# Attention, a gated MoE and a token/channel MLP in one kernel: queue order, shorter keys, the last pair's banks, the divided weight wait, and the first pair's early turns

### What does this kernel compute?

```python
def attn(q, k, v):                     # 4 batches, 8 heads, 576 positions, 64 wide, f32
    scores = q @ k.T / sqrt(64)
    scores = where(pos[:, None] // 64 >= pos[None, :] // 64, scores, -1e9)   # causal by blocks of 64
    attn = exp(scores - max(scores, -1))
    return attn / (sum(attn, -1) + 1e-9) @ v

def moe(x):                            # 4 x 576 x 512
    x_prev = x shifted by one position
    xk = mu_k * x + (1 - mu_k) * x_prev
    xr = mu_r * x + (1 - mu_r) * x_prev
    v = relu(xk @ w_k) ** 2 @ w_v      # 512 -> 1024 -> 512
    return sigmoid(xr @ w_r) * v

def moe2(x):                           # tokens 576 -> 256 -> 576, channels 512 -> 1536 -> 512
    u = x + (relu(x.T @ w_tok1) @ w_tok2).T
    return u + relu(u @ w_ch1) @ w_ch2

return moe2(moe(attn(q, k, v)))
```

### What was edited?

- The keys come in 1024 columns instead of 1152: both orders of the two heads, the second without its last two blocks. The first pair's keys come in four transfers instead of three. mu_k and mu_r come with the identity in one transfer.
- In the queue, each pair's next values and queries are issued before its inverses go out instead of after; the first pair's scaling of the second pair's queries goes from VectorE to GpSimd.
- The first pair turns the groups SMALL, THREES, FOURS (chunks 0 to 5) before the second pair's six scores and INVERSE, EIGHTS, SEVENS, SIXES after them, in banks of its own.
- The last pair turns SMALL, EIGHTS, SIXES, SEVENS after the first three groups, in banks 2, 7, 1 and 0.
- The MoE starts after all weight pieces but the last, and waits for the last before its second product.

```diff
@@ -51,6 +51,7 @@
 CTILES = -(-B * S // CT)
 CLAST = B * S - (CTILES - 1) * CT
 NB = S // BLOCK
+SHORT = S - 2 * BLOCK
 WARM = 13
 
 
@@ -71,14 +72,16 @@
           tuple((7, b) for b in range(4)), tuple((6, b) for b in range(4)),
           ((0, 0), (1, 0), (2, 0), (2, 1)), tuple((8, b) for b in range(4)))
 PIECES = ((),) + tuple((n,) for n in range(12)) + ((12, 13), (14, 15), ())
-TURNED_BANK = (4, 3, 5, 5, 4, 3, 7)
+TURNED_BANK, LAST_BANK, FIRST_BANK = (4, 3, 5, 5, 4, 3, 7), (4, 3, 5, 0, 1, 2, 7), (4, 5, 3, 4, 5, 7, 7)
 THREES, FOURS, INVERSE, SEVENS, SIXES, SMALL, EIGHTS = range(7)
 FRONT = (THREES, FOURS, SMALL)
+LAST_TURNS = (SMALL, EIGHTS, SIXES, SEVENS)
+FIRST_TURNS = (SMALL, THREES, FOURS, INVERSE, EIGHTS, SEVENS, SIXES)
 GROUP_OF = (SMALL, SMALL, SMALL, THREES, FOURS, FOURS, SIXES, SEVENS, EIGHTS)
 BY_ACT, BY_DVE = (THREES, FOURS, INVERSE, SIXES, SEVENS), (SMALL, EIGHTS)
 
 
-def program(nc, qT, kT, v, mu_k, mu_r, w_kr, w_v, w_t1, w_t2, w_c1, w_c2, const, out):
+def program(nc, qT, kT, v, w_kr, w_v, w_t1, w_t2, w_c1, w_c2, const, out):
     with ExitStack() as ctx:
         base = (nc.sbuf_base + 31) // 32 * 32
         ctx.enter_context(nc.sbuf_tensor("arena", [P, 212800 // 4], F32))
...
@@ -257,6 +261,10 @@
             return place_in(it, s, j, FIRST_EXPS, EXPS)
 
         def turn_count(it, s, g):
+            if isinstance(it, int) and it * 2 + s == 0:
+                return FIRST_TURNS.index(g)
+            if isinstance(it, int) and it * 2 + s == PAIRS - 1 and g > INVERSE:
+                return it * 14 + 7 * s + 3 + LAST_TURNS.index(g)
             return it * 14 + 7 * s + g
 
         def scores_of(s, j):
@@ -270,9 +278,14 @@
         def kept_by_dve(it, s, g):
             return it * 4 + 2 * s + BY_DVE.index(g) + 1
 
-        def turned_and_place(g):
-
-            bank = PS[:, TURNED_BANK[g], :]
+        def turned_bank_of(it, s, g):
+
+            pair = it * 2 + s if isinstance(it, int) else None
+            return {0: FIRST_BANK, PAIRS - 1: LAST_BANK}.get(pair, TURNED_BANK)[g]
+
+        def turned_and_place(it, s, g):
+
+            bank = PS[:, turned_bank_of(it, s, g), :]
             if g == SMALL:
                 return bank, PT[:, 0:4 * P]
             if g == FOURS:
@@ -305,14 +318,14 @@
                 pair = it * 2 + s
                 if later(it):
                     sp.wait_ge(s_ready, pair * 9 - 9)
-                sp.dma_start(KR[:, s, :, :], kT[pair]).then_inc(k_in[s], 16)
+                sp.dma_start(KR[:, s, :], kT[pair]).then_inc(k_in[s], 16)
 
             def queries(it, s):
                 pair = it * 2 + s
                 if later(it - 1):
                     sp.wait_ge(q_kept, pair - 3)
                 elif later(it):
-                    sp.wait_ge(first_q, 3 + s)
+                    sp.wait_ge(second_q if s else first_q, 1 if s else 3)
                 sp.dma_start(QR[:, s, :, :], qT[pair]).then_inc(q_in[s], 16)
 
             def values(it, s):
@@ -351,33 +364,31 @@
                 ws = slice(n * size, n * size + size)
                 sp.dma_start(raw[:, ws], w[:, ws]).then_inc(landed, 16)
 
-            sp.dma_start(KR[:, 0, :, 0:4 * BLOCK], kT[0][:, :, 0:4 * BLOCK]).then_inc(first_key, 16)
+            sp.dma_start(KR[:, 0, 0:4 * BLOCK], kT[0][:, 0:4 * BLOCK]).then_inc(first_key, 16)
             sp.dma_start(QR[:, 0, EARLY, :], qT[0][:, EARLY, :]).then_inc(first_query, 16)
-            sp.dma_start(KR[:, 0, :, 4 * BLOCK:6 * BLOCK], kT[0][:, :, 4 * BLOCK:6 * BLOCK]).then_inc(second_key, 16)
+            sp.dma_start(KR[:, 0, S:S + 6 * BLOCK], kT[0][:, S:S + 6 * BLOCK]).then_inc(second_key, 16)
             sp.dma_start(QR[:, 0, MIDDLE, :], qT[0][:, MIDDLE, :]).then_inc(second_query, 16)
-            sp.dma_start(KR[:, 0, :, 6 * BLOCK:S], kT[0][:, :, 6 * BLOCK:S]).then_inc(k_in[0], 16)
+            sp.dma_start(KR[:, 0, 4 * BLOCK:S], kT[0][:, 4 * BLOCK:S]).then_inc(k_in[0], 16)
+            sp.dma_start(KR[:, 0, S + 6 * BLOCK:S + SHORT], kT[0][:, S + 6 * BLOCK:S + SHORT]).then_inc(last_key, 16)
             sp.dma_start(QR[:, 0, LATE, :], qT[0][:, LATE, :]).then_inc(q_in[0], 16)
             queries(0, 1)
             keys(0, 1)
-            sp.dma_start(IDF[:, :], const).then_inc(const_in, 16)
+            sp.dma_start(CONST[:, :], const).then_inc(const_in, 16)
             values(0, 0)
             queries(1, 0)
+            keys(1, 0)
             queries(1, 1)
-            keys(1, 0)
             for n in range(PAIRS):
-                inverses_out(*divmod(n, 2))
                 if n + 1 < PAIRS:
                     values(*divmod(n + 1, 2))
                 if n + 4 < PAIRS:
                     queries(*divmod(n + 4, 2))
+                inverses_out(*divmod(n, 2))
                 inverses_in(*divmod(n, 2))
                 for i in PIECES[n]:
                     weights(i)
                 if n + 3 < PAIRS:
                     keys(*divmod(n + 3, 2))
-                if n == 3:
-                    sp.dma_start(MU[:, 0, :], mu_k.rearrange("(c p) -> p c", p=P), allow_slow_non_contiguous=True).then_inc(mu_in, 16)
-                    sp.dma_start(MU[:, 1, :], mu_r.rearrange("(c p) -> p c", p=P), allow_slow_non_contiguous=True).then_inc(mu_in, 16)
 
 
             sp.wait_ge(tok_zero, 2)
@@ -467,7 +478,7 @@
                 elif j == 3:
                     pe.wait_ge(k_in[s], it * 16 + 16)
                     if pair == 1:
-                        pe.wait_ge(first_q, 4)
+                        pe.wait_ge(second_q, 1)
                     else:
                         pe.wait_ge(q_kept, pair - 1)
                 elif j == 4 and pair == 0:
@@ -475,6 +486,7 @@
                     pe.wait_ge(first_q, 2)
                 elif j == 6 and pair == 0:
                     pe.wait_ge(k_in[0], 16)
+                    pe.wait_ge(last_key, 16)
                     pe.wait_ge(first_q, 3)
 
                 if j in (3, 4, 5) and pair:
@@ -485,7 +497,9 @@
                     pe.wait_ge(exp_done, raised(it, s, 3) + E_FREE)
                 elif j == 8:
                     pe.wait_ge(exp_done, raised(it, s, 5) + E_FREE)
-                    if pair:
+                    if pair == 1:
+                        pe.wait_ge(pt_act, kept_by_act(0, 0, INVERSE))
+                    elif pair:
                         pe.wait_ge(pt_dve, kept_by_dve(*prior, SMALL))
                 elif j == 7:
                     pe.wait_ge(exp_done, raised(it, s, 4) + E_FREE)
@@ -494,36 +508,42 @@
                     swapped = SWAPPED[j + c]
                     for h in range(2):
                         rows = slice(DH, P) if h != swapped else slice(0, DH)
+                        keys = KR[rows, s, (0 if swapped else S) + lo:(0 if swapped else S) + hi]
                         last = nc.tensor.matmul(PS[DH * h:DH * h + DH, bank + c, at0:at0 + hi - lo], QS[rows, s, j + c, :],
-                                                KR[rows, s, swapped, lo:hi], start=True, stop=True)
+                                                keys, start=True, stop=True)
                 last.then_inc(s_ready, 1)
 
             def turn(it, s, g):
 
                 pair = it * 2 + s
                 prior = divmod(pair - 1, 2)
-                if g == THREES:
-                    pe.wait_ge(exp_done, raised(it, s, 5 if pair else 8) + E_FREE)
-                    if pair:
-                        pe.wait_ge(pt_act, kept_by_act(*prior, SIXES))
+                if pair == 0:
+                    pe.wait_ge(exp_done, {SMALL: 4, THREES: 6, FOURS: 6}.get(g, 9) + E_FREE)
+                    if g == INVERSE:
+                        pe.wait_ge(rinv_done, 1)
+                    elif g == SEVENS:
+                        pe.wait_ge(pt_act, kept_by_act(0, 0, THREES))
+                    elif g == SIXES:
+                        pe.wait_ge(pt_act, kept_by_act(0, 0, FOURS))
+                    elif g == EIGHTS:
+                        pe.wait_ge(pt_dve, kept_by_dve(0, 0, SMALL))
+                elif g == THREES:
+                    pe.wait_ge(exp_done, raised(it, s, 5) + E_FREE)
+                    pe.wait_ge(pt_act, kept_by_act(*prior, SEVENS if pair == 1 else SIXES))
                 elif g == FOURS:
                     pe.wait_ge(exp_done, raised(it, s, 8) + E_FREE)
                 elif g == INVERSE:
                     pe.wait_ge(rinv_done, pair + 1)
-                    if pair:
-                        pe.wait_ge(pt_act, kept_by_act(*prior, SEVENS))
-                elif g == SEVENS:
-                    pe.wait_ge(exp_done, raised(it, s, 7) + E_FREE)
-                    pe.wait_ge(pt_act, kept_by_act(it, s, INVERSE))
-                elif g == SIXES:
-                    pe.wait_ge(pt_act, kept_by_act(it, s, THREES))
-                elif g == SMALL:
-                    pe.wait_ge(pt_act, kept_by_act(it, s, FOURS))
+                    pe.wait_ge(pt_act, kept_by_act(*prior, SEVENS))
+                elif g in (SEVENS, SIXES, SMALL):
```

(65 more changed lines are left out.)

### What does the profiler show before the change?

One profiled execution on the slowest core, in us unless ns is written; L12 is line 12 of the kernel. 1 busy time (PEld: TensorE's weight loads), 2 busy tenths in 40 slices (PEclk: granted clock), 3 DMA queues, 4 the chain that ended last, 5 costly groups with the idle time before them and its releaser, 6 DMA issues.

```text
span 754.5 us, 12514 instructions
## 1 busy us (share of the span) xinstructions
PE 745.1 (99%) x4618; PEld 630.1 (84%) x4618; DVE 352.7 (47%) x706; ACT 232.5 (31%) x569; POOL 208.7 (28%) x170
## 2 busy tenths in 40 slices
PE   7999999999999999999999999999999999999998
PEld 5777777798988989898988898888888888888898
DVE  4776788755646465565676734212230330222030
ACT  5887888833232323323113011200200110020020
POOL 0344455663434344444360098000000000000000
PEclk9999999999999999999999999999999999999999
DMA  6576766430202001020227460001000100100010
GB/s 204 181 214 202 215 212 199 137 110 1 42 0 35 7 13 30 0 42 0 42 83 228 92 223 2 1 0 56 0 0 0 56 0 0 56 0 0 0 56 29
DMA packets 67573, 52.22 MB, mean 69 GB/s; under 512 B 41808, under 2 KB 54480, under 8 KB 67024
## 3 DMA queue, kind: packets, MB, share of 16 engines
q1 hardware_dynamic: 67536, 51.73, 23.5%
HBM read 42.21 MB, written 9.51 MB: 69 GB/s over the span
## 4 chain that ended last, share of the span: by engine, by line
PE 95%; DMA 1%; DVE 1%; SPq 1%; issue 1%; ACT 0%; DVEq 0%; ACTq 0%
PE PS L456 79%; PE PS L526 6%; PE PS L497 5%; PE PS L543 3%; PE PS L558 3%; DMA SPREAD<-inverse 1%; DVE UL L941 0%; PE PS L581 0%; SPq L323 0%; ACT PR L1015 0%; SPq L316 0%; DVE NMAX L718 0%; ACT PT L1025 0%; SPq L343 0%; SPq L322 0%
## 5 line engine op out<-in xcount | busy, mean ns | idle before, releaser
L1109 ACT ACTIVATE HH<-PS 128x512 fp32r<-128x512 f32 (+1 forms) x60 | 33.3, 555 | 250.0 <-PE PS L456 250.0
L456 PE MATMUL PS<-UH,C_HI 128*128 128x512 f32 (+1 forms) x240 | 88.5, 369 | 0.1
L456 PE MATMUL PS<-UH,C_LO 128*128 128x512 f32 (+1 forms) x240 | 88.4, 368 | 0.0
L456 PE MATMUL PS<-HH,C_LO 128*128 128x512 f32 (+1 forms) x240 | 88.4, 368 | 0.0
L456 PE MATMUL PS<-UL,C_HI 128*128 128x512 f32 (+1 forms) x240 | 88.4, 368 | 0.0
L456 PE MATMUL PS<-HH,C_HI 128*128 128x512 f32 (+1 forms) x240 | 88.4, 368 | 0.0
L1015 ACT ACTIVATE PR<-PS,NMAX 128x256 f32<-128x256 f32 (+3 forms) x144 | 74.9, 533 | 14.8 <-DVE NMAX L718 13.1
L980 DVE SCALAR_TENSOR_TENSOR HL_FRONT<-PS,HH 128x512 fp32r<-128x512 f32 (+1 forms) x50 | 31.9, 638 | 92.4 <-ACT HH L1109 92.4
L456 PE MATMUL PS<-HL_FRONT,C_HI 128*128 128x512 f32 (+1 forms) x200 | 73.7, 368 | 0.0
L1119 POOL TENSOR_TENSOR K2L<-RB,K2H 128x384 fp32r<-128x384 f32 x48 | 49.2, 1025 | 77.6 <-ACT K2H L1069 77.6
L718 DVE TENSOR_REDUCE NMAX<-PS 128x1 f32<-128x256 f32 (+3 forms) x144 | 61.8, 484 | 16.8 <-PE PS L497 16.2
(11 more groups left out here) (102 smaller groups left out, 1425.3 us busy)
## 6 DMA issues: line engine op xcount, KB each, us to landing
KR<-in_kT SPq DMA_DIRECT2D x15, 576.0 KB, 5.8
C_RAW<-in_w_c SPq DMA_DIRECT2D x4, 1536.0 KB, 10.2
QR<-in_qT SPq DMA_DIRECT2D x15, 320.0 KB, 3.8
SPREAD<-inverse SPq DMA_DIRECT2D x32, 144.0 KB, 3.4
VB<-in_v SPq DMA_DIRECT2D x16, 256.0 KB, 2.7
out<-XU SPq DMA_DIRECT2D x4, 1024.0 KB, 3.9
xt<-TURNED SPq DMA_DIRECT2D x60, 64.0 KB, 2.0
WKR_RAW<-in_w_kr SPq DMA_DIRECT2D x8, 384.0 KB, 4.7
```

The source lines that it names most:

```text
L456: last = nc.tensor.matmul(o, a, b, start=start and i == 0, stop=stop and i == n - 1)
L1109: nc.scalar.activation(HH[:, f, 0:width], PS[:, f % 3, 0:width], ACT.Relu).then_inc(h_hi, 1)
```

### How long did it take before?

| what | value |
|---|---|
| timed runs | 753.93 us (753.37 to 755.84), 3 runs |
| the profiled execution | 756.28 us, span 754.5 us |
| TensorE (PE) busy | 745.1 us, 99% |
| VectorE (DVE) busy | 352.7 us, 47% |
| ScalarE (ACT) busy | 232.5 us, 31% |
| GpSimd (POOL) busy | 208.7 us, 28% |
| mean granted TensorE clock | 0.998 of full |
| chain that ended last | PE 95%, DMA 1%, DVE 1%, SP queue 1%, issue 1% |
| first MoE matmul starts at | 154.88 us |

### What happened to the run time?

The kernel now needs 0.73% less time.

The kernel after takes 750.91 us, the median of 14 runs (749.9 to 753.6), beside 756.84 us for 14 runs of the kernel before (753.37 to 760.18): a ratio of 0.9927, 95% interval 0.9911 to 0.9944, or 5.5 us less by that ratio (the two medians lie 5.9 us apart). Measured a second time, beside 17 new runs of the kernel before, it gave 0.9931 (0.9911 to 0.9951). The forecast difference was 5.2 us, a ratio of 0.9931. The forecast time of 748.7 us is 2.2 us low, because the three runs of before that were known then (753.93 us) lie at the low end of the 14; the first three of the runs after gave 752.6 to 753.6 us, above the forecast range, and their median of 752.93 us is only 1.0 us under those three runs of before. The eleven later runs of each differ by 7.2 us (757.98 and 750.81). What set the first three apart is not known.

The account below looks back on a forecast made before the run. TensorE was taken to bound the kernel, so only its waits and low clock could be won. First pair 2.9, middle pairs 1.0 and last pair 1.3 sum to 5.2 us: 753.9 - 5.2 = 748.7 us, range 747.0 to 751.0.

Parts of the forecast that it names:

- the hole of 1.93 us: First pair: TensorE waits 1.93 us for the last two exponentials before turning any block; twelve blocks were to fill it.
- the 1.7 us of clock loss: First pair: granted clock of 0.51 and 0.64 in two 2 us windows costs 1.7 us; most was expected to go.
- ScalarE's limit: First pair: ScalarE's exponentials of the second pair become the limit before its front product, cutting 3.6 us at most to 2.9.
- off the path: Shorter keys and the moved scaling save DMA and VectorE time that does not set the kernel's time; no gain counted.
- a danger of the new transfers: First pair: the extra key transfer and the identity land late, TensorE idles longer at low clock; part of a 757 us case.
- both waits, 1.0 us: Middle pairs: TensorE's waits for the scaled front product, 1.0 us in two pairs, vanish with values and queries issued before inverses.
- 0.9 and 0.4 us of waits: Last pair: own banks remove 0.9 us waiting for ScalarE's copies, small blocks turned first remove 0.4 us for VectorE's copy.
- its term: First pair: the gain taken for filling TensorE's wait and avoiding most of the clock loss, 2.9 us.

### Why the forecast came close in sum and was wrong in its parts

The main cause of the measured 5.5 us (ratio 0.9927) is TensorE's idle and slow time at the two ends of attention; a smaller part, with an uncertainty as large as itself, is the inverses' return in the middle. With the inverses' round trip taken out of both kernels, so that no middle pair waits, one takes 0.9958 and the other 0.9909 of the time of the kernel before: 0.49%, 3.7 us (some 1.8 us either way), is the first and the last pair. At full clock these two kernels are 2.5 us apart (752.33 and 749.88 us); the rest comes from the low clock of the first pair, which the first of them had in three of seven runs, 2.1 us longer than its others, and the second in none of five. What is left, 3.2 us of waiting for the return in the kernel before against about 1.5 in the one after, is the middle pairs, about 1.7 us.

- *TensorE bounds the kernel, and only its waits and its low clock can be won.* Right. In all ten profiles the time from the first MoE matmul to the end stayed at 599.6 to 599.7 us, and a middle step without a wait at 8.75 us; every difference lay in the waits and the clock of attention.
- *First pair: the hole of 1.93 us is filled, most of the 1.7 us of clock loss goes too, and ScalarE limits the gain to 2.9 us.* The first two are right, the size and the limit are not. In the profile the first front product starts at 17.16 instead of 20.62 us, 3.46 us sooner, at full granted clock throughout, where it was 0.51 and 0.64 in two windows of 2 us before. But the low clock of before was taken from one execution, and 30 of 63 timed runs of that kernel show none of it. With the new queue order alone, which leaves the first pair's work as it was, the profile had the clock at 1.00 and the front product at 18.50 us; against that the change gives 1.34 us. The 3.7 us of both ends less the last pair's 1.58 leave some 2.1 us for the first, between the two cases. ScalarE's limit was not seen: in the profile after, TensorE waits for ScalarE once in attention, 0.99 us in the first pair's own scores, and not before a front product.
- *Shorter keys and the moved scaling are off the path, worth nothing.* This step failed. The early turns need the identity sooner, and with the early turns on the old key transfers TensorE waited 0.9 and 2.0 us for it (it landed 6.2 and 6.5 us after its issue at 5.55 us); in the kernel after it is issued at 4.98 us, lands after 4.8 us, and the wait is gone. The forecast named this as a danger of the new transfers, with the wrong sign: they carry fewer bytes and take it away. Against a first pair at full clock, the second pair's first turn came 0.2 to 0.5 us sooner with the early turns on the old keys (20.86 and 21.18 instead of 21.36 us) and 1.3 to 1.6 us with the whole change (20.03 and 19.78). In timed runs the early turns and the new queue order on the old keys took 754.54 us and the whole change 750.70 on the same chip, all at full clock. Of these 3.8 us the last pair explains 1.1 to 1.6 and the earlier start 1.2 to 1.4; where the other 0.8 to 1.5 us lie is open. The shorter keys, their split and the moved scaling were not tried by themselves, so that their share is found by subtraction only.
- *Middle pairs: both waits, 1.0 us, vanish, since queries no longer stand between the inverses and their spread.* This step failed. The queries then stand in front of the inverses instead. In the kernel before with this order alone, the way out grew from 2.3 to 2.9 us, the way back fell from 5.5 to 4.1, and the return as a whole only from 7.8 to 7.1 us; a wait of 0.7 us stayed. In the same change TensorE gets its head start, which takes time away from the return: with the early turns alone the delay of the middle pairs rose from 1.64 to 4.70 us, and the ratio was 0.9995. In the profile after, the wait is 2.2 us in three pairs and the delay 3.32 us, so in the profiles the term of 1.0 us came out as a loss of 1.7 us. The timed runs are kinder: the order by itself gives 0.1%, which its interval does not tell from nothing, but putting the old order back into the kernel after raises its ratio from 0.9927 to 0.9961, 2.5 us. That the middle pairs gained about 1.7 us in timed runs, more than forecast, does not bear out the mechanism: no profile of the change shows the waits gone.
- *Last pair: 0.9 and 0.4 us of waits go, and the divided weight wait keeps them.* Right, a little more than forecast. The stretch from the last pair's first turn to the MoE fell from 7.32 to 5.74 us, 1.58 us; it was 5.74 us again with this part alone, and the MoE did not pay it back. In timed runs at the same clock this part alone gave 1.1 us.
- *The time of 748.7 us.* The base was off: the three runs of before that were known (753.93 us) were among its fastest, and over 14 runs it took 756.84 us; the first three runs of the kernel after were its slowest, only 1.0 us under that base. That the difference over all runs, 5.5 us, lies so near the forecast 5.2 is in part luck: the first pair gave less than its term, the middle pairs more and for another reason, and a part that was put at nothing carried some of the gain.

What stays open: why the profiled executions after (752.93 and 753.62 us) lie 2 to 3 us above the median of its runs. Of its 20 runs, four took 752.6 to 753.6 us, the two profiled ones among them, and sixteen 749.9 to 751.8. The delay in the middle pairs of the two profiles, 3.32 and 4.25 us against the 1.5 us that the timed runs without the return give, would account for it, but no execution near the median was seen in a trace. Also open is what sets whether the clock falls in the first pair of the kernel before.

### What carries over to other kernels?

When an early stage is speeded up, look at which transfer must come back before the next steps, and give the gain only as far as that return is shorter than the new schedule: here the early turns alone won 2.6 us at the start, of which 1.6 us were a low clock that only some executions have, and lost 3.1 us in the middle. Moving a large transfer from behind a small one to ahead of it does not take it out of the way, and both legs of a round trip have to be summed before a wait is struck off. And a term that comes from the clock, or from a wait of half a microsecond, wants more than one execution: take the difference from timed runs with the wait removed, and compare runs of the same granted clock. Before a part of a change is put at nothing, ask what the other parts will need sooner because of it: here the early turns needed the identity, and the shorter keys in front of it brought it.

### What did the runs show that was not expected?

- The same instructions got two clocks. The kernel before was granted 0.51 and 0.64 of full speed at 14 to 18 us, and two other kernels with the same first pair 0.50 and 0.68, and 0.50 and 0.72; from 8 to 14 us TensorE had been busy for 3.6 us in all three. A fourth had 1.00 there, with 3.7 us busy from 8 to 14 us but its wait earlier. With the early turns on the old keys and the new order, TensorE sat idle for nearly all of 10 to 12 us (0.11 us busy) and the clock stayed at 1.00.
- A write of 4.5 KB to DRAM let its waiter go 1.3 to 1.4 us after issue in the last four pairs of the kernel before, where no queries stood before it or behind it, and up to 5.2 us after in the kernel after, behind values and queries.
- The profiled executions of a kernel need not be its usual ones: the delay of the middle pairs that two profiles put at 3.3 and 4.3 us cost about 1.5 us in timed runs.
